# Attention and two expert layers in one kernel: zero rows, early weight units and the routing products are put elsewhere

### Which function is being tuned?

```python
def reference(**kwargs):                 # B=2, H=8, S=768, D=64; N=1536 rows, 512 wide
    attn_out = _attn_ref(q, k, v, n_global=8, n_local=96)   # softmax over 8 global + 96 local keys, distance bias
    x = attn_out.transpose(0, 2, 1, 3).reshape(N, 512)
    x = _moe_ref(x, phi, w1, w2)         # soft experts: 8 experts x 4 slots, F=1024
    return _moe2_ref(x, w_gate, w_noise, noise, w1, w2)     # noisy top 2 of 8 experts, F=1024

def _moe_ref(x, phi, w1, w2):
    logits = x @ phi                     # 1536 x 32
    slot_input = softmax(logits, 0).T @ x
    slot_out[e] = relu(slot_input[e] @ w1[e]) @ w2[e]
    return softmax(logits, 1) @ slot_out

def _moe2_ref(x, w_gate, w_noise, noise, w1, w2):
    noisy = x @ w_gate + log1p(exp(x @ w_noise)) * noise
    for each of the two best experts e of a row:
        out[row] += weight * (relu(x[row] @ w1[e]) @ w2[e])
```

### What does the change do?

Four things are changed.

- The zero rows were written in two parts of 1.5 MB from within attention. They are now written in one transfer, issued after the last of the four first gathers has arrived, and GpSimd waits for them ahead of each scatter and no longer ahead of its loop.
- Buffers of attention lie elsewhere, so that units 6, 7 and 8 (the last in two halves) have conditions of their own that hold sooner. Units 4 and 5 move up one pair of heads.
- The routing products stand ahead of the last two of four weight splits on TensorE; VectorE does one split ahead of the routing tables and not two. The first two fetched tiles are brought into place by products with an identity, directly from the gathered rows, without a copy by ScalarE and a transpose.
- The second routed expert's down weights are issued after two gathers have arrived, and the third's ahead of the fourth's up weights, after one scatter.

```diff
     FIRST = 4
+    DIRECT = 2
+    EARLY_HALF = 5
...
-        v_own[0], v_win[0], qT[0], kT[0] = view(2, QB, HD), view(2, QB - 2, HD), view(S), view(QB, WIN)
-
-        bias8 = view(H, BCOLS)
-        assert GENERAL_AT <= top[0] - 2 * BCOLS
+        bias_low = view(H - 2, BCOLS)
+        qT[0], kT[0], v_own[0], v_win[0] = view(S), view(QB, WIN), view(2, QB, HD), view(2, QB - 2, HD)
+        assert top[0] >= EARLY_HALF * UNIT // 2
+
+        general_from = top[0]
         prob = [view(2, WIN) for _ in range(NB)]
         probT = [view(2, 2, P) for _ in range(2)]
-        general_end = top[0]
-        v_win[1], v_own[1], qT[1], kT[1] = view(2, QB - 2, HD), view(2, QB, HD), view(S), view(QB, WIN)
+        v_win[1] = view(2, QB - 2, HD)
+        bias_high = view(2, BCOLS)
+        general_end = X_AT - QB * WIN - S - 2 * QB * HD
+        top[0] = general_end
+        v_own[1], qT[1], kT[1] = view(2, QB, HD), view(S), view(QB, WIN)
...
-            return 2 if n > 2 * E + RING2 else 1
+            return 2 if n > 2 * E + RING2 or n == EARLY + 2 else 1
...
-        ZERO_AFTER = (PAIRS - 1, NPAIR - 4)
...
                 for h in range(halves(n)):
-                    if h:
+                    if h and n == EARLY + 2:
+                        sp.wait_ge(heads_ready, UPB * B)
+                    elif h:
                         sp.wait_ge(unit_loaded[slot_of(n)], loaded(n) - 16)
...
-            UNIT_AFTER = [p for p in range(-1, NPAIR - 2) if p != PAIRS - 1]
+            UNIT_AFTER = range(-1, EARLY - 1)
...
-                if p in ZERO_AFTER:
-                    sp.wait_ge(zeros_made, 1)
-                    part = ZERO_AFTER.index(p)
-                    first, end = [TT * n // len(ZERO_AFTER) for n in (part, part + 1)]
-                    sp.dma_start(out.rearrange("(n p) d -> p n d", p=P)[:, first:end, :],
-                                 zero_row[:].unsqueeze(1).to_broadcast([P, end - first, DM])).then_inc(rows_zeroed, 16)
...
-            sp.wait_ge(heads_ready, UPB * B - QB)
             sp.wait_ge(qk_transposed, 3 * NPAIR)
...
-            order = [*range(EARLY, down1), up2, down1, up3, down2, *range(down3, 4 * E)]
-            sums_before = {down3: 1, up4: 3}
+            order = [*range(EARLY, down1), up2, down1, down2, up3, *range(down3, 4 * E)]
+            sums_before = {down2: 1, down3: 2, up4: 3}
             for n in order:
                 m = before_unit(n)
+                if n == EARLY + 1:
+                    sp.wait_ge(logits_ready, 2 * (UPB * B - QB))
                 if n == EARLY + 2:
-                    sp.wait_ge(heads_ready, UPB * B)
+                    sp.wait_ge(heads_ready, UPB * B - QB)
                 if n == EARLY + DURING:
                     sp.wait_ge(part_ready, 1)
-                if n == up3:
-                    sp.wait_ge(c4_ready, 1)
+                if n == down1:
+                    sp.wait_ge(first_arrived[0], 16)
+                    sp.wait_ge(first_arrived[1], 16)
+                if n == down2:
+                    sp.wait_ge(first_arrived[FIRST - 1], 16)
+                    sp.wait_ge(zeros_made, 1)
+                    sp.dma_start(out[0:N].rearrange("(n p) d -> p n d", p=P),
+                                 zero_row[:].unsqueeze(1).to_broadcast([P, TT, DM])).then_inc(rows_zeroed, 16)
...
-            pool.wait_ge(rows_zeroed, 16 * len(ZERO_AFTER))
...
-                    pool.wait_ge(c4_ready, i + FIRST)
+                    pool.wait_ge(c4_ready, i + (FIRST - DIRECT))
...
+                pool.wait_ge(rows_zeroed, 16)
                 pool.wait_ge(out_added, 16 * i + ZEROED)
...
-            for c in range(REST):
+            for c in range(REST // 2):
                 split_low(c)
             store_g(1)
+            for c in range(REST // 2, REST):
+                split_low(c)
...
-            for n in range(2):
-                place_first(n)
...
-            for c in range(REST, REST + 2):
-                split_low(0, c)
+            split_low(0, REST)
             dve.wait_ge(slots_routed, 1)
...
-            for c in range(REST + 2, FC):
+            for c in range(REST + 1, FC):
                 split_low(0, c)
...
             wait_unit(pe, (1, 2, 0))
-            for c in range(REST):
-                if c == 2:
-                    slots_up(1)
+            for c in range(REST // 2):
                 split_rest(c)
+            slots_up(1)
...
             last.then_inc(slots_routed, 1)
+            for c in range(REST // 2, REST):
+                split_rest(c)
+
+            def spread_first(n):
+                pe.wait_ge(first_arrived[n], 16)
+                if n:
+                    pe.wait_ge(c4T_stored, n)
+                for r in range(NG):
+                    last = mm(bank[7][r * SLOTS:(r + 1) * SLOTS, 0:P], c_first[:, n, 0:SLOTS], ident[:], start=True, stop=True)
+                last.then_inc(c4T_ready, 1)
...
             keep_warm(8)
-            transpose_c4(0, used=False)
+            spread_first(0)
             pe.wait_ge(g_stored, 1)
             hidden(0, 0, used=False)
-            transpose_c4(1)
+            spread_first(1)
```

More of the change, by code:

```diff
@@ L152, in attention_two_moe_layers, with bias_of @@
         v_own, v_win, qT, kT = [[None, None] for _ in range(4)]
-        v_own[0], v_win[0], qT[0], kT[0] = view(2, QB, HD), view(2, QB - 2, HD), view(S), view(QB, WIN)
-        bias8 = view(H, BCOLS)
-        assert GENERAL_AT <= top[0] - 2 * BCOLS
+        bias_low = view(H - 2, BCOLS)
+        qT[0], kT[0], v_own[0], v_win[0] = view(S), view(QB, WIN), view(2, QB, HD), view(2, QB - 2, HD)
+        assert top[0] >= EARLY_HALF * UNIT // 2
+        general_from = top[0]
         prob = [view(2, WIN) for _ in range(NB)]
         probT = [view(2, 2, P) for _ in range(2)]
-        general_end = top[0]
-        v_win[1], v_own[1], qT[1], kT[1] = view(2, QB - 2, HD), view(2, QB, HD), view(S), view(QB, WIN)
+        v_win[1] = view(2, QB - 2, HD)
[3 more added lines that the diff above has]
+        v_own[1], qT[1], kT[1] = view(2, QB, HD), view(S), view(QB, WIN)
+        def bias_of(h):
+            return bias_low[:, h, :] if h < H - 2 else bias_high[:, h - H + 2, :]
         assert B > 1
@@ L164, in attention_two_moe_layers @@
         rel, col, penalty = [view(BCOLS) for _ in range(3)]
-        top[0], limit[0] = GENERAL_AT, general_end
+        top[0], limit[0] = general_from, general_end
         rel_all = view(S)
@@ L174, in attention_two_moe_layers @@
         probT_all = view(QB, P)
-        q_block = view(P)
+        q_block = sb("q_block", [P, P])[:, :]
         tmp_all, far_all, bias_all = logit_all, prob_all, loc_all
@@ L483, in _ @@
             load_v(1)
-            UNIT_AFTER = [p for p in range(-1, NPAIR - 2) if p != PAIRS - 1]
-            assert len(UNIT_AFTER) == EARLY
+            UNIT_AFTER = range(-1, EARLY - 1)
             for p in range(-1, NPAIR - 2):
@@ L864, in split_low @@
                 copy(w_lo[0][:, c, :], REST_BANK[c % 2][:]).then_inc(w_rest_stored, 1)
-            for c in range(REST):
+            for c in range(REST // 2):
                 split_low(c)
             store_g(1)
+            for c in range(REST // 2, REST):
+                split_low(c)
             def place_first(n):
                 act.wait_ge(first_arrived[n], 16)
-                if n:
+                if n > DIRECT:
                     act.wait_ge(c4T_ready, n)
@@ L952, in make_bias @@
             def make_bias(h):
-                vec.scalar_tensor_tensor(bias8[:, h, :], rel, -SLOPES[h] / SCALE, penalty, ALU.mult, ALU.add).then_inc(bias_made, 1)
+                vec.scalar_tensor_tensor(bias_of(h), rel, -SLOPES[h] / SCALE, penalty, ALU.mult, ALU.add).then_inc(bias_made, 1)
             def store_counts():
@@ L1024, in _ @@
                             assert own_steps[0] == ROUND, own_steps
+                vec.memset(credit[:, 2:3], 0.0).then_inc(logits_ready, 2 * (UPB * B - QB))
             with vec.Else():
@@ L1052, in logits @@
                             out=prob[u % NB][:, h, off:], in0=score_bank(u, h)[:, off:WIN],
-                            in1=bias8[:, 2 * pp + h, n0:n0 + nb], scale=-SCALE, scalar=3.0e38,
+                            in1=bias_of(2 * pp + h)[:, n0:n0 + nb], scale=-SCALE, scalar=3.0e38,
                             op0=ALU.add, op1=ALU.min, accum_out=neg_max[:, u % 2, h:h + 1]).then_inc(logits_ready, 1)
@@ L1588, in _, with transpose_c4 @@
             last.then_inc(slots_routed, 1)
-            def transpose_c4(n, used=True):
-                pe.wait_ge(c4_ready, n + 1)
-                if used:
-                    pe.wait_ge(c4T_stored, n)
+            for c in range(REST // 2, REST):
[3 more added lines that the diff above has]
+                if n:
+                    pe.wait_ge(c4T_stored, n)
+                for r in range(NG):
+                    last = mm(bank[7][r * SLOTS:(r + 1) * SLOTS, 0:P], c_first[:, n, 0:SLOTS], ident[:], start=True, stop=True)
+                last.then_inc(c4T_ready, 1)
```

(3 more changed lines are left out.)

### Where does the old version spend its time?

One profiled execution on the slowest core, in us unless ns is written; L12 is line 12 of the kernel. 1 busy time (PEld: TensorE's weight loads), 2 busy tenths in 40 slices (PEclk: granted clock), 3 DMA queues, 4 the chain that ended last, 5 costly groups with the idle time before them and its releaser, 6 DMA issues.

```text
span 385.5 us, 8691 instructions
## 1 busy us (share of the span) xinstructions
PE 354.3 (92%) x2904; PEld 253.9 (66%) x2904; DVE 191.8 (50%) x640; ACT 168.5 (44%) x437; POOL 214.4 (56%) x422
## 2 busy tenths in 40 slices
PE   7688899999888999878999999999999999999990
PEld 7465677776563444635777777777777777777770
DVE  2899999999462011384362634525426327253210
ACT  3567688887241100151552725425336236353310
POOL 4756777787401050013267758668676676757641
PEclk9999999999997999989899999999999999999996
DMA  9989899999999999995878889859868752423542
GB/s 172 244 232 319 233 235 274 288 300 363 401 399 345 378 398 393 397 404 204 274 200 219 205 253 262 254 141 194 245 142 246 196 115 32 57 32 34 56 48 35
DMA packets 71993, 88.87 MB, mean 231 GB/s; under 512 B 41632, under 2 KB 42128, under 8 KB 71952
## 3 DMA queue, kind: packets, MB, share of 16 engines
q1 hardware_dynamic: 66464, 79.84, 63.4%
q0 software_dynamic: 5200, 8.49, 15.9%
q10 hardware_dynamic: 288, 0.00, 0.0%
HBM read 77.33 MB, written 10.99 MB: 229 GB/s over the span
## 4 chain that ended last, share of the span: by engine, by line
PE 66%; DVE 11%; ACT 10%; issue 9%; DMA 2%; DVEq 1%; POOLq 0%; ACTq 0%
PE y_bank L1619 26%; PE y_bank L1622 13%; ACT arena L803 9%; PE h_banks L1608 5%; PE h_banks L1486 5%; PE y_bank L1523 4%; DVE arena L1070 3%; PE bank L1554 3%; PE bank L1292 3%; DVE arena L954 2%; DVE row_total L1058 2%; PE h_banks L1292 1%; DMA counts_i<-in_n_local 1%; DMA arena<-slot_rows,fetch_i 1%; PE h_banks L1472 1%
## 5 line engine op out<-in xcount | busy, mean ns | idle before, releaser
L1244 DVE SCALAR_TENSOR_TENSOR hT_lo<-h_banks,hT_hi 128x512 fp32r<-128x512 f32 x56 | 38.6, 691 | 110.8 <-ACT hT_hi L886 110.5
L1619 PE MATMUL y_bank<-w_hi,hT_hi 128*128 128x512 f32 x224 | 91.6, 409 | 0.5 <-ACT hT_hi L886 0.5
L1619 PE MATMUL y_bank<-w_lo,hT_hi 128*128 128x512 f32 x224 | 88.5, 395 | 0.0
L886 ACT ACTIVATE hT_hi<-h_banks 128x512 fp32r<-128x512 f32 x56 | 33.4, 599 | 99.0 <-PE y_bank L1622 52.5
L564 POOL TENSOR_TENSOR turn_mark<-turn_mark 128x1 f32<-128x1 f32 x135 | 42.9, 321 | 37.7 <-DMA out_rows<-arena,add_row 15.1
L1622 PE MATMUL y_bank<-w_hi,hT_lo 128*128 128x512 f32 x224 | 60.1, 390 | 0.0
L628 POOL TENSOR_TENSOR arena<-arena,row_inv 128x512 f32<-128x512 f32 (+1 forms) x48 | 46.3, 978 | 23.1 <-DVE row_inv L1062 23.1
L803 ACT ACTIVATE arena<-arena,neg_max 128x256 f32<-128x256 f32 (+1 forms) x96 | 45.9, 479 | 24.1 <-DVE neg_max L1051 24.1
L725 POOL DMA_INDIRECT out_rows<-arena,add_row x28 | 44.8, 1599 | 14.2 <-issue 14.2
L1619 PEld LDWEIGHTS y_bank<-w_hi,hT_hi 128*128 128x128 f32 x224 | 44.1, 197 | 10.8 <-issue 2.7
L1622 PEld LDWEIGHTS y_bank<-w_hi,hT_lo 128*128 128x128 f32 x224 | 42.2, 188 | 9.3
(11 more groups left out here) (200 smaller groups left out, 533.2 us busy)
## 6 DMA issues: line engine op xcount, KB each, us to landing
weight_ring<-in_moe_w SPq DMA_DIRECT2D x15, 2048.0 KB, 12.6
weight_ring<-in_moe_w SPq DMA_DIRECT2D x24, 1024.0 KB, 5.6
arena<-in_moe_w SPq DMA_DIRECT2D x5, 2048.0 KB, 12.2
arena<-in_q SPq DMA_DIRECT2D x16, 192.0 KB, 4.6
arena<-in_k SPq DMA_DIRECT2D x16, 192.0 KB, 5.3
arena<-in_v SPq DMA_DIRECT2D x8, 384.0 KB, 5.0
out_rows<-zero_row SPq DMA_DIRECT2D x2, 1536.0 KB, 10.7
out_rows<-arena,add_row POOLq DMA_INDIRECT x28, 4.9
```

The lines of the kernel that those rows point to most:

```text
L1244: vec.scalar_tensor_tensor(hidden_of(hT_lo, half), h_banks[half][:, :, 0:FR], 0.0, hidden_of(hT_hi, half), ALU.max, ALU.subtract).then_inc ...
L1619: mm(y_of(i), hT_hi[:, n, :], w[e % 2][:, n, :], start=(n == 0 and w is w_hi), stop=False)
```

### How fast was the old version?

| | |
|---|---|
| time, median of 3 runs | 392.18 us (390.24 to 393.48) |
| profiled execution, own time | 387.2 us |
| its span | 385.5 us |
| TensorE busy | 354.3 us, 92% |
| VectorE busy | 191.8 us, 50% |
| ScalarE busy | 168.5 us, 44% |
| GpSimd busy | 214.4 us, 56% |
| bytes moved by DMA | 88.87 MB, mean 231 GB/s |
| chain that ended last, by engine | PE 66%, DVE 11%, ACT 10%, issue 9%, DMA 2% |

### Faster or slower?

The edit cost 2.8% of the run time.

| | median | runs | span of the profiled execution |
|---|---|---|---|
| before | 391.21 us | 390.17 to 393.48 | 385.5 us |
| after | 403.0 us | 400.83 to 403.7 | 401.4 us |

The ratio is 1.0284, with a 95% interval of 1.0219 to 1.0349.

The account below looks back on a forecast made before the run. TensorE's own chain of products was taken as the bound, weight loads close behind. 1 us certain from the routing end plus 1 to 2 us from weights in ordinary runs gave 390.0 us, range 386.5 to 393.0.

Parts of the forecast that it names:

- The strongest way to be slower: Routed loop: zeros issued near 185 us land after the first scatter's start, third down weights come late, ScalarE stalls; 395 us, slower 0.06.
- the sum: Whole kernel: 1 us certain from the routing end, plus 1 to 2 us from weights in ordinary runs.
- the rival: Routed loop: late zeros delay the first scatter and third down weights, ScalarE stalls before a hidden store; 395 us, slower 0.06.
- That the zero rows land before the first scatter: Loop start: zeros issued near 185 us; landing after 197.57 us, the first scatter's start, was only the slower case.
- That 3 MB less in the full stretch can't be used: Saturated DMA stretch: about 8 us of zero writes leave, mostly unusable; the unit awaiting soft input products still issues at 116.7 us.
- 4 us more slack: Last soft weight unit: some 4 us more slack, worth nothing in the profiled execution, something in timed runs.
- The 1 to 2 us that ordinary runs were to win from weights: Weight loads: 1 to 2 us more gained in ordinary timed runs, beyond the certain 1 us.
- The routing end: Routing to hidden products: gathers released about 2 us sooner, hidden products at about 182.4 instead of 183.16 us; 0.8, perhaps 1 us.
- The gap between the profiled execution and the timed runs: Whole kernel: timed runs are 5 us longer than the profiled execution, so more slack for weights is worth something there.

### Why was the prediction wrong?

The prediction was 390.0 us, a gain of 1 to 3 us; the kernel took 403.0 us against 391.21 us before. The main cause: weight loads in pairs of 1 MB slow the scatters. The change holds the second down weights behind two gathers, puts 3 MB of zero rows ahead of the third down weights and holds these until the first scatter has landed. The load queue is then in arrears: slots of the ring are free before their loads go out, so the queue waits for landings alone and sends the second half of one unit and the first half of the next together. The median scatter took 8.3 us from issue to landing instead of 5.1 us, and those behind a pair 8.2 to 9.3 us. GpSimd waits for each scatter before it can issue the next and place the coefficients of a coming tile, so scatters came every 9.4 us from 218 to 275 us, where a tile takes TensorE 6.4 us, and TensorE stood idle 12.7 us of 80 and ran at a granted clock of 0.88 in that part. A wait that forbids two halves at a time, with the loads let out no sooner, brought the scatters to 4.8 us and the ratio to 1.014, against 1.028 for the change in its own comparison (before took 391.2 us there and 385.6 to 386.6 us in the series of the experiments, without the changed kernel beside it). Loads of 2 MB in one piece, put into the kernel before alone, made the same slow scatters and cost 2.4%. The wait together with the old order and no hold on the second down weights brought the changed kernel to 1.002 of the time of before.

Point by point:

- **The strongest way to be slower.** The prediction named the right lines, the late zero rows and the third down weights that wait for the first scatter, but gave them 395 us, a chance of 0.06 and the wrong mechanism: ScalarE stalling on weights. ScalarE waited 1.5 us for weights in the whole loop. This is the step that failed: the sum has no term for the later loads, and the rival prices them as lateness alone. The loads were priced one by one, by when each must be there. What a queue in arrears does to other transfers that share the engines was not asked, though GpSimd's chain of scatter and gather was in plain sight: it already waited 15.1 us for scatters in before. Each of the three delays alone, put into the kernel before, cost 1.4% (the hold on the second down weights), 2.1% (the zero rows) and 2.9% (order and holds of the third and fourth). Together they cost 2.8% in the comparison of the change, and would be 4.2% if its 403.0 us stood against the 386.6 us that before took in the experiments: less than their sum of 6.4% either way. That all three feed the same arrears would explain it, but that is argued and not shown; of the zero rows' part, 2.9 us of waiting came straight from the first scatter, which waited 5.4 us for them.
- **That the zero rows land before the first scatter.** They did, at 196.6 us, but the scatter waited 2.0 us for them and so starts at 197.6 us as before. TensorE didn't lose its lead by that: the hidden products of the tile at 218.41 us are still 2.8 us ahead of before (221.20 us), and 0.5 us ahead of an execution of the old routing at full clock (218.88 us). The lead was lost behind 218 us, to the pairs. With pairs forbidden the zero rows landed at 200.3 us, and that did cost TensorE a wait of 3.6 us.
- **That 3 MB less in the full stretch can't be used.** Right. The DMA engines stood nearly idle from 114 to 118 us (3% busy), since the next unit still waited for the soft layer's input. The prediction gave the last soft unit 4 us more slack; it landed 0.8 us sooner, and TensorE waited 0.6 us for it. In the old layout at full clock that wait was 0.5 us. In a profile of the old layout TensorE waited 1.10 us for routed up weights at 169 us, in the changed kernel 1.11 us. The 1 to 2 us that ordinary runs were to win from weights were not seen: with buffers and sooner units in place and the old queue behind them, the kernel took 1.0046 of before.
- **The routing end.** Predicted 0.8 to 1 us, seen 3.2 us (179.98 against 183.16 us). About 2 us of that are not the change's: in the profiled execution of before the granted clock was 0.72 from 115 to 127 us. In an execution of before with one more wait in the load queue, and the same products, it was 1.00, and the hidden products of the old routing started at 181.15 us. What is left is 1.2 us, near the forecast, but it hangs on the hold of the second down weights, which the prediction doesn't name there. Without it, the gather left 1.95 us sooner but took 5.8 us instead of 3.5 us (that the loads beside it are why is argued), and the routing part alone came to 0.999.
- **The gap between the profiled execution and the timed runs** (387.2 and 392.2 us) was read as a sign of waits for weights. In the later series the same kernel took 385.6 to 386.6 us, and no run of the layout shows a gain. Nothing bears that reading out.

Why a scatter of 256 KB waits so long beside 2 MB stays open. The Trainium skill (DMA: Bandwidth & Descriptors, Queues, rings and completion order) says that each DMA engine takes turns between the queues that have work for it, packet by packet. If the packets of both are of like size, a scatter with an eighth of the bytes would by that rule alone be through well before the pair (an estimate from the rule). The trace doesn't show this: the scatter of 218.92 us was waited for until 227.6 us, and the pair issued at 217.8 us had landed at 227.5 us. Nor are two halves needed: the scatter of 267.14 us went out 0.4 us behind a single half and took 7.5 us, where scatters with no fresh load ahead took 4.8 to 5.0 us (275.45 and 281.31 us). Whether the scatter's additions, which read and write memory, or the packets' sizes weigh in was not tried.

### What carries over to other kernels?

When a serial chain of small transfers (gather, scatter, gather) paces a loop, bound the bytes that bulk loads keep in flight beside it, by a wait and not by hoping that the loads are on time; a split into halves does nothing once the next unit's half follows at once. Moving traffic later costs arrears there, even where every load would still be in time for its reader. And before a start time is compared between two profiles, look at the granted clock ahead of it: one stretch of 12 us at 0.72 made 2 us that no code had made.

### Not expected

- Scatters and loads fell into step and stayed there for six tiles: pairs at 217.8, 227.5, 236.9, 247.0 and 256.9 us and a single half at 266.7 us, scatters at 218.9, 228.4, 237.9, 247.3, 257.5 and 267.1 us. Each waits for its own transfer, the two end together, and so they start together again. It ended when the queue had no free slot for the next half: behind the half of 266.7 us nothing goes out until 277.0 us.
- The rate of bytes was the same with and without this (219 and 221 GB/s from 200 to 280 us), and the DMA share hardly differs (0.82 and 0.75); the landing time of the small transfers shows the trouble, 8.3 against 5.1 us.
- Putting two pieces of traffic into attention that are harmless one by one, the zero rows and units 4 and 5 one pair of heads sooner, delayed key loads so that the soft layer began 6 us later.
